# Attention by pairs of heads, with x turned and split out of PSUM pair by pair

## The edit

Jobs of a tile are taken pair of heads by pair of heads (128 columns of x). A pair's output lies in one PSUM bank; it is normalized, turned, and split straight from PSUM into `x_high` and `x_low`, which now hold all 1536 tokens, while the next pair runs; `xT` is gone, and the first net's result is split from PSUM too. The sinks of two heads are turned once and weighed in one product of twice the columns. Every stage of a unit has its own place in the order. Filler products between units are gone; 8 + 3 stand at the start. In tile 0 ScalarE alone copies the turned probabilities, VectorE takes the high parts of 5 weight chunks, and 8 of the 13 early chunks are split after the attention. From job 2 on the low part of q is GpSimd's. q is loaded once instead of twice, and the first job is loaded and split in two pieces. The masks and the flag for unusual limits take fewer steps, values come by pair, and there is one late weight slot less.

The diff, cut to its core:

```diff
-EARLY, LATE, STAGES, GDEPTH, PTN, OUTS = 13, 19, 3, 3, 3, 4
-FILLERS, FILL_BANK = 16, 5
+EARLY, LATE, STAGES, GDEPTH, PTN, OUTS, VALUES = 13, 18, 3, 3, 3, 4, 3
+EARLY_QUERIES = 2
+FILLERS, LATER_FILLERS, FILL_BANK = 8, 3, 5
+ALONE = dict(scores=0, neg=.5, exp=1, high_q=.1, high_k=.1, low_q=.6, low_k=.6, load=1, gather=1.9, turn_sinks=3.2, copy_sinks=3.5, weigh_sinks=4.3, turn=2.1, copy=2.5,
+             weigh=4, norm=4.6, turn_x=6.3, high_x=6.6, low_x=7.1, values=4.1, sinks=1.5)
+FIRST_STAGES, FIRST_CUTS = (8, 10, 12), (17, 21, 25, 29, 33)
...
-        self.jobs = [(s, hb) for s in range(len(self.segments)) for hb in range(self.hpb)]
+        self.per = P // hd
+        self.jobs = [(s, kc * self.per + n) for t in range(self.nt) for kc in range(self.kc)
+                     for s in range(len(self.segments)) if self.segments[s][0] == t for n in range(self.per)]
...
     def turn_prob(self, u):
-        who = "vector" if self.geo.job(j)[2] == 0 and n % 2 == 0 else "scalar"
...
+            if last and j == geo.jobs_of(t, kc)[-1]:
+                place(at, "norm", pair)
+                place(at, "turn_x", action=lambda kc=kc: self.turn_x(t, kc))
+                place(at, "high_x", t, kc)
+                place(at, "low_x", t, kc)
...
-        self.layout = {"S": [0, 4], "T": [2, 6], "O": [3, 7]}
+        self.layout = {"S": [0, 4, 1], "T": [2, 6], "O": [3, 7], "X": [5]}
...
-            if m == 0:
-                self.add("later_masks")
-            if what == 4:
-                self.add("fill")
-            if m >= 20 and m % 8 == 5 and self.can_cut():
-                self.cut_weights()
...
-        xT = sbuf(ctx, "xT", [P, KC, geo.tokens])
-        xh = sbuf(ctx, "x_high", [P, KC, TILE], F32R)
-        xl = sbuf(ctx, "x_low", [P, KC, TILE], F32R)
+        xh = sbuf(ctx, "x_high", [P, KC, geo.tokens], F32R)
+        xl = sbuf(ctx, "x_low", [P, KC, geo.tokens], F32R)
...
                 elif kind == "turn":
-                    if with_sinks:
-                        rows = len(sinks) * SINKS
-                        done = ten.transpose(bk[0:rows, 2 * P:3 * P], psink[:, i, 0:rows], identity[:])
...
+                elif kind == "turn_sinks":
+                    ten.transpose(bank[order.bank[step]][0:rows, 0:P], psink[:, pair % 2, 0:rows],
+                                  identity[:]).then_inc(sem["s_sinks_turned"], 1)
+                elif kind == "weigh_sinks":
+                    ten.matmul(bank[order.bank[("weigh", pair)]][:, places[0] * P:(places[-1] + 1) * P],
+                               sinkT[0:rows, pair % 2, :], vsink[0:rows, pair % KC, 0:len(places) * P], start=False,
+                               stop=True, skip_group_check=True).then_inc(sem["s_sinks_pv"], 1)
...
+                elif kind == "low_x":
+                    vec.tensor_tensor(x_low(t, kc), bank[order.bank[("turn_x", t, kc)]][:, :],
+                                      x_high(t, kc).bitcast(F32), ALU.subtract).then_inc(sem["s_x_low0"], 1)
...
+                elif kind == "high_x":
+                    sca.copy(x_high(t, kc), bank[order.bank[("turn_x", t, kc)]][:, :]).then_inc(sem["s_x_high0"], 1)
...
-                    for kc in range(KC):
-                        sca.copy(xh[:, kc, :], xT[:, kc, cols]).then_inc(sem["s_x_high"], 1)
...
+                gps.tensor_tensor(qcut[HD:P, i, q1:q2], qraw[:, i, q1:q2], qcut[0:HD, i, q1:q2].bitcast(F32),
+                                  ALU.subtract).then_inc(sem["s_low_q"], 1)
```

More of the change, by code:

```diff
@@ L48, in __init__ @@
         self.maxq = max(len(s[2]) for s in self.segments)
+        self.maxv = max(sum(n for *_, n in self.values_of(t)) for t in range(self.nt))
         self.maxk = max(s[2][-1] - max(s[2][0] - 1, 0) + 1 for s in self.segments)
@@ L55, in job, with values_of, jobs_of, last_job @@
         return s, hb, t, b, qbs, max(qbs[0] - 1, 0)
+    def values_of(self, t):
+        found, place = [], 0
+        for s, (tt, b, qbs) in enumerate(self.segments):
+            if tt == t:
+                k0 = max(qbs[0] - 1, 0)
+                found.append((s, b, k0, place, qbs[-1] - k0 + 1))
+                place += qbs[-1] - k0 + 1
+        return found
+    def jobs_of(self, t, kc):
+        return [j for j, (s, hb) in enumerate(self.jobs) if self.segments[s][0] == t and hb // self.per == kc]
+    def last_job(self, s):
+        return max(j for j, (x, _) in enumerate(self.jobs) if x == s)
     def last_unit(self, j):
@@ L65, in with_sinks, with pair_of, place_of, sinks_in @@
         return sum(bool(self.outside(self.job(i)[4])) for i in range(j + 1))
+    def pair_of(self, j):
+        s, hb = self.jobs[j]
+        return self.segments[s][0] * self.kc + hb // self.per
+    def place_of(self, j, n):
+        s, hb, t, b, qbs, k0 = self.job(j)
+        return b * self.nb + qbs[n] - t * self.tb
+    def sinks_in(self, b):
+        return max(len(self.outside(s[2])) for s in self.segments if s[1] == b)
+    def sinks_of(self, pair):
+        jobs = [j for j in self.jobs_of(*divmod(pair, self.kc)) if self.outside(self.job(j)[4])]
+        return jobs, [self.place_of(jobs[0], n) for n in self.outside(self.job(jobs[0])[4])]
+    def cuts_of(self, j):
+        nq, nk = self.keys_of(j)
+        if j > 0:
+            return [(0, nq, 0, nk)]
+        return [(0, 2 * P, 0, 2 * KB), (2 * P, nq, 2 * KB, nk)]
+    def cut_before(self, j, n=0):
+        return j + 1 if j > 0 else n
+    def cut_until(self, j, n):
+        return j + 2 if j > 0 else 1 + n // 2
     def keys_of(self, j):
@@ L152, in cut_weights @@
         self.slot_free[n] = self.last_of_slot.get(slot)
+        self.cut_by[n] = (self.cutter, self.count(f"s_weight_high_{self.cutter}"))
         self.add("cut", n)
@@ L199, in attention, with place @@
         due = []
[L201 to L204, removed]
+        def place(at, stage, *what, action=None):
+            due.append((at + lag[stage], len(due), action if action else lambda: self.add(stage, *what)))
         for m, u in enumerate(units):
             j, n = geo.units[u]
-            at = m * pace
-            due.append((at, 0, lambda u=u: self.scores(u)))
-            if n == 0 and j + 1 < len(geo.jobs):
[L211 to L219, removed]
@@ L220, in attention @@
-        end = (len(units) - 1) * pace + weigh_lag
-        for kc in range(geo.kc):
-            due.append((end + x_lag * (kc + 1), 5, lambda kc=kc: self.turn_x(t, kc)))
+            at, kc, b = m * pace, geo.jobs[j][1] // geo.per, geo.job(j)[3]
+            pair = t * geo.kc + kc
+            outside, last = geo.outside(geo.job(j)[4]), u == geo.last_unit(j)
+            place(at, "scores", action=lambda u=u: self.scores(u))
+            place(at, "neg", u)
+            place(at, "exp", u)
+            if n == 0 and j + 1 < len(geo.jobs):
+                begin = at + (2 * pace if j == 0 else 0)
+                for stage in ("high_q", "high_k", "low_q", "low_k"):
+                    place(begin, stage, j + 1)
+                if j + 3 < len(geo.jobs):
+                    place(begin, "load", j + 3)
@@ new lines, in attention @@
+            if n == 0 and j == geo.jobs_of(t, kc)[0] and pair <= geo.nt * geo.kc - VALUES:
+                place(at, "values", pair + VALUES - 1)
+            if outside and b not in self.sinks_seen:
+                self.sinks_seen.add(b)
+                place(at, "sinks", b)
+            if last and outside:
+                place(at, "gather", j)
+            place(at, "turn", action=lambda u=u: self.turn_prob(u))
+            place(at, "copy", u)
+            place(at, "weigh", action=lambda u=u: self.weigh(u))
@@ new lines, in attention @@
+            if last and j == geo.sinks_of(pair)[0][-1]:
+                place(at, "turn_sinks", action=lambda pair=pair: self.turn_sinks(pair))
+                place(at, "copy_sinks", pair)
+                place(at, "weigh_sinks", pair)
+            if last and j == geo.jobs_of(t, kc)[-1]:
[3 more added lines that the diff above has]
+                place(at, "low_x", t, kc)
@@ L238, in tick, with up @@
             self.beside.pop(0)[2]()
-    def up(self, net, t, f, kind):
-        self.take_bank("up", ("up", net, t, f, kind))
+    def up(self, net, t, f, kind, first=0, end=None):
+        end = self.geo.kc if end is None else end
+        if first == 0:
+            ring = self.layout["up"]
+            reader = self.reader.get(ring[(self.turn.get("up", -1) + 1) % len(ring)])
+            if reader:
+                self.have(*reader)
+            self.take_bank("up", ("up", net, t, f, kind))
         cut = self.cut_of(net, t, f, kind)
-        self.steps_up += 1
-        self.up_no[(net, t, f, kind)] = self.steps_up
-        for kc in range(self.geo.kc):
+        for kc in range(first, end):
             self.add("up", net, t, f, kind, kc, cut)
             self.tick()
-        self.last_of_slot[self.slot_of[(net, t, f, kind)]] = ("s_up", self.steps_up)
+        if end == self.geo.kc:
+            self.steps_up += 1
```

(188 more changed lines are left out.)

481 lines of the change are left out of this document (206 added, 275 removed).

## The program it belongs to

```python
batch, n_heads, seq, head_dim = (2, 8, 768, 64)
n_sink, window = (4, 128)
scores = scale * np.matmul(q, k.transpose(0, 1, 3, 2))
keep = is_sink | in_window          # key < 4, or 0 <= query - key < 128
scores = np.where(keep, scores, -1000000000.0)
a = np.exp(scores - np.max(scores, axis=-1, keepdims=True))
a = a / (np.sum(a, axis=-1, keepdims=True) + 1e-09)
x = np.matmul(a, v).transpose(0, 2, 1, 3).reshape(B * S, H * D)   # 1536 x 512
h = x @ w_in                                                     # 512 x 2048
x = np.where(h >= 1, h, np.where(h <= -1, 0.0, (h + 1) ** 2 / 4)) @ w_out
x = (1 / (1 + np.exp(-(x @ w_gate))) * (x @ w_val)) @ w_out2       # 512 x 1536, then back to 512
```

## Baseline

| | |
|---|---|
| time, median of 3 runs | 714.25 us (714.22 to 715.68) |
| the profiled execution: its time, its span | 715.2 us, 712.6 us |
| busy: PE, DVE, ACT, POOL | 690.7, 326.1, 299.2, 232.0 us |
| 0 to 20 us: busy PE, DVE, ACT, POOL; granted clock | 14.75, 14.61, 7.86, 7.33 us; 0.75 |
| 20 to 40 us, the same | 16.34, 17.31, 13.46, 11.51 us; 1.00 |
| 40 to 60 us: busy PE, DVE, ACT, POOL; granted clock | 18.66, 16.88, 14.98, 13.17 us; 1.00 |
| 60 to 70 us, the same | 7.57, 5.73, 4.49, 1.04 us; 0.83 |
| 80 to 680 us: busy PE | 594.1 of 600 us |
| 680 to 712 us: busy PE | 29.26 of 32 us |

### One profiled run, no edit

How to read it: one execution, slowest core, us unless ns; L and a number is a source line. 1 busy time by engine, 2 the same in 40 slices (tenths; PEclk the granted TensorE clock), 3 DMA queues, 4 the chain that set the end, 5 groups by cost and what they waited for, 6 DMA issues and landing times.

```text
span 712.6 us, 9127 instructions
## 1 busy us (share of the span) xinstructions
PE 690.7 (97%) x3330; PEld 560.2 (79%) x3336; DVE 326.1 (46%) x672; ACT 299.2 (42%) x679; POOL 232.0 (33%) x179
## 2 busy tenths in 40 slices
PE   7898999999899999999999999999999999999998
PEld 4676887888778877888887878888888888888886
DVE  7795766676665566446554732111221122211121
ACT  3685555655554555446455551112421122411122
POOL 4473124554521354327488660002400010400011
PEclk7999999999999999999999999999999999999999
DMA  8653223535231231214355341000220001400001
GB/s 219 190 147 102 70 66 91 174 111 161 75 98 50 78 108 46 74 45 132 90 163 161 106 144 32 1 0 30 79 99 1 0 16 30 148 16 0 1 16 59
DMA packets 63132, 57.52 MB, mean 81 GB/s; under 512 B 4688, under 2 KB 47696, under 8 KB 63088
## 3 DMA queue, kind: packets, MB, share of 16 engines
q1 hardware_dynamic: 62928, 56.68, 27.2%
q10 hardware_dynamic: 160, 0.26, 0.1%
HBM read 53.77 MB, written 3.15 MB: 80 GB/s over the span
## 4 chain that ended last, share of the span: by engine, by line
PE 81%; DVE 8%; ACT 3%; DMA 3%; POOL 2%; issue 2%; DVEq 0%; ACTq 0%; POOLq 0%
PE bank L474 23%; PE bank L476 22%; PE bank L475 22%; PE bank L536 4%; PE bank L514 2%; PE bank L499 2%; POOL weight_low_early L885 2%; PE bank L541 1%; DVE half_activated L723 1%; PE bank L500 1%; DMA weight_stage<-in_w_val 1%; DVE q_cut L620 1%; DVE x_low L715 1%; ACT weight_high_early L810 1%; DMA weight_stage<-in_w_in 1%
## 5 line engine op out<-in xcount | busy, mean ns | idle before, releaser
L885 POOL TENSOR_TENSOR weight_low_early<-weight_stage,weight_high_early 128x512 fp32r<-128x512 f32 x119 | 161.9, 1365 | 389.5 <-ACT weight_high_early L810 389.0
L730 DVE TENSOR_TENSOR g_full<-bank,half_activated 128x512 f32<-128x512 f32 x84 | 58.0, 691 | 189.1 <-PE bank L476 161.8
L474 PE MATMUL bank<-x_high,weight_high_early 128*128 128x512 f32 x312 | 127.1, 408 | 2.9 <-issue 2.4
L476 PE MATMUL bank<-x_high,weight_low_early 128*128 128x512 f32 x312 | 122.6, 393 | 0.0
L475 PE MATMUL bank<-x_low,weight_high_early 128*128 128x512 f32 x312 | 122.5, 393 | 0.0
L845 ACT CAST g_high<-g_full 128x512 fp32r<-128x512 f32 x84 | 51.9, 618 | 111.1 <-DVE g_full L730 110.6
L735 DVE TENSOR_TENSOR g_low<-g_full,g_high 128x512 fp32r<-128x512 f32 x84 | 72.3, 860 | 48.7 <-ACT g_high L845 47.9
L810 ACT CAST weight_high_early<-weight_stage 128x512 fp32r<-128x512 f32 x119 | 72.4, 615 | 35.1 <-PE bank L476 10.9
L779 ACT ACTIVATE prob<-neg_scores,neg_max 128x260 f32<-128x260 f32 (+1 forms) x96 | 47.4, 493 | 80.9 <-DVE neg_max L661 80.4
L474 PE MATMUL bank<-g_high,weight_high_early 128*128 128x512 f32 x192 | 79.6, 415 | 0.0
L476 PE MATMUL bank<-g_high,weight_low_early 128*128 128x512 f32 x192 | 75.3, 392 | 0.0
(11 more groups left out here) (92 smaller groups left out, 1062.6 us busy)
## 6 DMA issues: line engine op xcount, KB each, us to landing
weight_stage<-in_w_mid SPq DMA_DIRECT2D x42, 256.0 KB, 2.7
weight_stage<-in_w_in SPq DMA_DIRECT2D x40, 256.0 KB, 2.7
weight_stage<-in_w_out SPq DMA_DIRECT2D x20, 256.0 KB, 2.6
weight_stage<-in_w_gate SPq DMA_DIRECT2D x18, 256.0 KB, 2.8
weight_stage<-in_w_val SPq DMA_DIRECT2D x18, 256.0 KB, 2.9
q_raw<-in_qT SPq DMA_DIRECT2D x30, 128.0 KB, 3.0
out<-out_stage SPq DMA_DIRECT2D x12, 256.0 KB, 2.1
k_raw<-in_kT SPq DMA_DIRECT2D x16, 165.0 KB, 3.0
```

Of the source, the lines that this page charges most:

```text
L474: ten.matmul(dst, lhs[0], rhs[0], start=first, stop=False)
L476: return ten.matmul(dst, lhs[1], rhs[0], start=False, stop=last)
L730: vec.tensor_tensor(gfull[:, i, :], bk[:, :], half[:, i, :], ALU.max if net == 0 else ALU.mult).then_inc(sem["s_full"], 1)
L885: gps.tensor_tensor(slot_low[slot], wstage[:, n % STAGES, :], slot_high[slot].bitcast(F32), ALU.subtract).then_inc(sem["s_weight_low"], 1)
```

## On the chip

Run time went up by 5.0%.

The changed kernel takes 749.9 us (median of 4 runs, 747.2 to 751.45); the kernel before, in 4 runs, 714.24 us. The ratio is 1.0495, with a 95% interval of 1.0458 to 1.0532: slower by 5%. The profiled execution took 750.45 us with a span of 748.6 us. The first product of the first net starts at 74.0 us instead of 64.2 us (9.8 us of the loss), and from it to the end 674.6 us pass instead of 648.4 us (26.2 us).

What follows compares the result with a forecast made beforehand. TensorE was taken to bound the kernel from 64.2 us on, and ScalarE the attention of tile 0 before that. 714.25 - 10 (the opening) - 4 (tiles 1 and 2) gave about 700 us, in 80% of cases between 692 and 708.

Steps and rivals of the forecast that it cites:

- the opening: Attention of tile 0, running alone before TensorE bounds the kernel from 64.2 us on: 10 us to be won.
- the opening's bound: In tile 0's attention ScalarE becomes the limit: some 41 us for 32 units, 44 us with pipeline ends, against 50 us.
- the start: Setup before tile 0's attention: being shorter, it should let the attention begin about 1.5 us earlier.
- the attention: Attention of tile 0, from its first masked scores until done: 44 us instead of 50 us, 6 us less.
- the tail: Turning and splitting x after tile 0's attention: pair by pair leaves one quarter in the open, winning 2.5 of 4.4 us.
- The second term: Tiles 1 and 2: no wait for a whole tile's x, one turn of sinks for two heads; 4 of 6 us won.
- Weights split later: Weight chunks split after tile 0's attention should fit beside the first products; no size given.
- The strongest way to the other side: Without fillers TensorE's clock falls in tile 0's attention, its work there doubles: some 25 us more, about 725 us; slower 0.07.

## Review

### Why the prediction was wrong

The forecast was 700 us, 14 us faster; the kernel takes 749.9 us.

- **Main cause: the load of k.** k is needed in both halves of the partitions. The change loads it with one transfer whose outermost dimension is the two copies, instead of one transfer for each half. During it the DMA share is 0.13 of 16 engines at 51 GB/s, where stretches of loads before showed 1.1 at 290 GB/s. With k alone put back into two transfers the changed kernel took 712.7 us instead of 749.9; with this one part alone the kernel before took 748.3 us instead of 715.2. By that rate (an estimate) a k transfer of 264 KB, the size in tile 0, takes about 5.4 us, and the two of two jobs some 11 us, while the loads of q on the chain of waits began 14 to 15 us apart (28.4, 42.6, 57.7 us). So the loads set the pace of the opening, and q, issued behind k, landed in 10.2 instead of 3.0 us. That each row of k is read twice is not the cause: with k in two transfers the kernel reads as much (54.81 MB from HBM in both) and is 37.2 us faster. A single transfer with another outermost dimension was not tried: that this dimension is what holds k to two engines is argued, from the share of 0.13, and not shown.
- **The step that failed** was the opening's bound: ScalarE as the limit, by its busy sum, 41 us of work and 44 us with pipeline ends. The forecast gave the loads no term at all and did not look at the shape of the new k transfer. Instead loads of q fill 33.4 us of the chain between 20 and 75 us, ScalarE stands 18.0 us for them, and the first product starts at 74.0 us instead of 64.2.
- **With the loads put right, ScalarE was not the limit either.** With k in two transfers the first product starts at 50.1 us: 14.1 us won, where 10 had been forecast (the start 1.6 us, forecast 1.5; the attention 8.5, forecast 6; the tail 4.0, forecast 2.5). ScalarE's rows came out near the forecast (15.5 + 6.1 us of exponentials, 10.7 us of copies, 4.6 us of high q), but rows of one engine overlap in time: theirs add up to some 40 us, and ScalarE was busy for 31.7 of the 41.4 us that the attention took. TensorE was busy for 38.1 us and has the largest part of the chain of waits. That 41.4 us lies near the forecast sum of 41 is luck.
- **The second term had the wrong sign.** 4 us were to be won beside the products. With k in two transfers 11.0 us were lost there (659.4 against 648.4 us from the first product to the end), all of it in waits: TensorE's busy time is the same within 0.6 us. The forecast counted the removed wait for a whole tile's x as a gain, but in the kernel before TensorE waited only 1.0 us in all for x beside the products. It overlooked that each pair now ends in a chain of its own: normalize, turn, split, and free the one PSUM bank that the pair's output shares with its turned x. TensorE waited 4.3 us for normalized x (0.5 before); with the turn moved later, it waited 10.9 us for that bank instead, and the kernel took 718.7 us. Waits on the negated maxima rose as much, from 1.3 to 5.1 us; what delays those was not tried, so this part of the loss stays open.
- **Weights split later** were forecast to fit, and did: with all 13 chunks split early the opening grew by 8.5 us, the rest shrank by 0.7 us, and the kernel took 718.8 us instead of 712.7.
- **The strongest way to the other side** was named as TensorE's lower clock without fillers, 725 us. The clock did fall, to 0.66 between 20 and 40 us and 0.50 between 50 and 60, but this went with waiting and not with the missing fillers: between 0 and 20 us TensorE was busy for 8.5 us only, where the kernel before had 14.75, and the kernel before, with all its fillers and k in one transfer, fell to 0.55 between 20 and 40 us as well. With fillers back and k still in one transfer the clock between 40 and 60 us was 0.91 (0.51 without them) and the kernel took 751.65 us; with k in two transfers and no fillers it was 0.99 between 20 and 40 us, and 0.50 only from 12 to 20 us. The direction was named, the mechanism was another.

### What to carry to other kernels

Read the transfers of a diff as closely as its instructions: here half as many transfers for the same bytes, with two copies as the outermost dimension, kept about two of 16 DMA engines busy and cost 37 us. A flat DMA share of 0.13 beside long landing times is the mark of it, and the tile that shows the wait (q) is the one queued behind, not the culprit (k). Take an engine's load from its busy time in a stretch, not from the sum of its rows: some 40 us of rows were 31.7 us of busy time. When a chain at the end of a stage is cut into one for each piece, count for every piece the buffer that the next one needs.

### What the runs showed of the hardware that was not expected

The changed kernel moved less (54.87 MB instead of 57.52) and was slower for its loads; with k in two transfers it moved the same 54.87 MB. Issuing, too, got longer: behind k in one transfer a q transfer's issue on the SyncE queue took up to 3.26 us (0.51 us in the median), and up to 5.86 us in the kernel before with that part alone; with k in two transfers none took more than 0.80 us. The clock of 0.50 in the second half of the changed kernel's opening cost nothing that could be measured, since the loads set the pace (751.65 us at the higher clock, in one run, and 749.9 us without).
